# First batch: the loads behind the first query tile wait until all keys have landed

### What is the reference?

```python
# 1. local + summary attention, 8 heads of 64: |i - j| < 16, and 24 block summaries
k_sum = k.reshape(B, H, nb, 32, D).max(axis=3)
v_sum = v.reshape(B, H, nb, 32, D).mean(axis=3)
scores_l = where(mask_l, scale * q @ k.T, -1e9)
scores_s = scale * q @ k_sum.T + log(32)
x = softmax(concat([scores_l, scores_s])) @ concat([v, v_sum])
# 2. causal attention of 4 experts (top 2 by a gate), summed into x
# 3. token mixing u = x + (x.T @ U @ V).T, then out = u + relu(u @ w_ch1) @ w_ch2
```

### Which lines change?

In batch 0 the sync queue waits, after the first step's two query transfers, until the keys of the last pair have landed. All its later loads (query tiles 1 to 3, value columns, value windows) are issued behind that wait. Batch 1 is as before.

```diff
                 sp.wait_ge(queries_zeroed, Q_RING)
                 for step in range(NT + 3):
+                    if step == 1 and b == 0:
+                        sp.wait_ge(keys_loaded[PAIRS - 1], 16)
                     if step < NT:
                         t, s = step, step % Q_RING
                         if t >= Q_RING:
```

### What did one profiled run look like?

The page is one execution under the profiler, slowest core; times in us unless marked ns, Lnnn a source line. Parts: engine busy times, 40 slices in busy tenths (PEclk is TensorE's granted clock), DMA queues, the critical chain, the costliest instruction groups (busy, mean ns, idle before and its releaser), DMA issues.

```text
span 459.3 us, 8008 instructions
## 1 busy us (share of the span) xinstructions
PE 437.5 (95%) x3292; PEld 371.2 (81%) x3292; DVE 188.1 (41%) x417; ACT 167.1 (36%) x357; POOL 62.4 (14%) x63
## 2 busy tenths in 40 slices
PE   1999999999999999979999999999999999999996
PEld 1788987888889987858888888888888888888885
DVE  7687376785676366551352442311111111111110
ACT  1676147664874147771322322213111113111112
POOL 4486100000002302000543330000000000000000
PEclk9999999999999999998999999999999999999999
DMA  8994029502346053000222510002000002000002
GB/s 254 251 231 121 2 69 269 145 4 59 82 113 219 14 136 128 4 1 0 70 70 72 180 46 24 1 0 93 0 1 0 0 2 91 1 0 0 1 0 91
DMA packets 25348, 32.68 MB, mean 71 GB/s; under 512 B 14720, under 2 KB 14736, under 8 KB 25312
## 3 DMA queue, kind: packets, MB, share of 16 engines
q1 hardware_dynamic: 24656, 29.57, 22.2%
q0 software_dynamic: 656, 2.60, 1.9%
HBM read 25.87 MB, written 3.15 MB: 63 GB/s over the span
## 4 chain that ended last, share of the span: by engine, by line
PE 87%; ACT 5%; DVE 2%; DMA 2%; issue 1%; SPq 1%; ACTq 0%; DVEq 0%
PE ps L919 21%; PE ps L920 21%; PE ps L918 21%; PE ps L991 4%; PE ps L873 4%; PE ps L972 3%; PE ps L900 3%; PE ps L957 2%; ACT probs L491 2%; PE ps L886 2%; PE ps L912 2%; PE ps L959 2%; PE ps L999 1%; DMA vT<-in_v_cols 1%; SPq L297 1%
## 5 line engine op out<-in xcount | busy, mean ns | idle before, releaser
L772 DVE SCALAR_TENSOR_TENSOR h_lo<-ps,h_hi 128x512 fp32r<-128x512 f32 x48 | 33.2, 692 | 140.5 <-ACT h_hi L530 139.8
L530 ACT ACTIVATE h_hi<-ps 128x512 fp32r<-128x512 f32 x48 | 28.8, 600 | 143.1 <-PE ps L920 142.8
L920 PE MATMUL ps<-h_hi,w2b_lo 128*128 128x512 f32 x156 | 61.4, 393 | 0.0
L919 PE MATMUL ps<-h_lo,w2b_hi 128*128 128x512 f32 x156 | 61.3, 393 | 0.0
L918 PE MATMUL ps<-h_hi,w2b_hi 128*128 128x512 f32 x156 | 60.7, 389 | 0.0
L919 PE MATMUL ps<-y_lo,wf_hi 128*128 128x512 f32 x96 | 38.1, 397 | 0.0
L918 PE MATMUL ps<-y_hi,wf_hi 128*128 128x512 f32 x96 | 38.0, 396 | 0.0
L920 PE MATMUL ps<-y_hi,wf_lo 128*128 128x512 f32 x96 | 38.0, 395 | 0.0
L873 PE MATMUL ps<-k_win,q_bd 128*128 128x120 f32 x192 | 27.6, 289 | 10.4 <-DVE k_win L620 10.1
L724 DVE TENSOR_REDUCE neg_max<-ps 128x1 f32<-128x768 f32 (+5 forms) x48 | 27.7, 619 | 18.7 <-PE ps L961 17.8
L919 PEld LDWEIGHTS ps<-h_lo,w2b_hi 128*128 128x128 f32 x156 | 29.3, 188 | 7.2
(11 more groups left out here) (134 smaller groups left out, 854.5 us busy)
## 6 DMA issues: line engine op xcount, KB each, us to landing
v_win<-in_v_rows SPq DMA_DIRECT2D x24, 195.0 KB, 2.9
stage<-in_w_up SPq DMA_DIRECT2D x8, 512.0 KB, 3.8
w_stage<-in_w_down SPq DMA_DIRECT2D x16, 256.0 KB, 4.1
kT<-in_k_cols SPq DMA_DIRECT2D x8, 400.0 KB, 5.5
q_bd<-in_q_tiles SPq DMA_DIRECT2D x48, 64.0 KB, 4.2
vT<-in_v_cols SPq DMA_DIRECT2D x8, 384.0 KB, 6.3
q_b<-q_a SPq DMA_DIRECT2D x16, 192.0 KB, 3.2
out_t<-out_sb SPq DMA_DIRECT2D x12, 256.0 KB, 2.0
```

The source lines that it names most:

```text
L530: nc.scalar.activation(h_hi[:, n % 2, :], bank(4 + n % 2), ACT.Relu).then_inc(h_hi_made, 1)
L772: nc.vector.scalar_tensor_tensor(h_lo[:, n % 2, :], bank(4 + n % 2), 0.0, h_hi[:, n % 2, :], ALU.max, ALU.subtract).then_inc(h_ready, 1)
L919: mm(out, w_hi, x_lo, start=False, stop=False, skip_group_check=True)
L920: return mm(out, w_lo, x_hi, start=False, stop=stop, skip_group_check=True)
```

### What were the times without the change?

| | |
|---|---|
| time, median of 3 runs | 461.16 us (460.88 to 461.5) |
| the profiled execution | 461.09 us, its span 459.3 us |
| TensorE matmul busy | 437.5 us (95%) |
| VectorE, ScalarE, GpSimd busy | 188.1, 167.1, 62.4 us |
| DMA, mean over the span | 71 GB/s; 228 GB/s in the first 40 us |

### Faster or slower?

Change in run time: +0.69%.

| | before | with the wait |
|---|---|---|
| median of 9 runs each | 461.24 us (459.83 to 462.95) | 464.87 us (463.25 to 465.9) |
| ratio, 95% interval | | 1.0069 (1.0048 to 1.009) |
| the profiled execution, its span | 461.09, 459.3 us | 465.9, 464.1 us |

What follows compares the result with a forecast made beforehand. The prediction took TensorE as nearly always busy after batch 0's chain of loads and value sums. It summed -0.3 us from the loads and 0 plus or minus 1 from the phase to 460.9 us, range 459.4 to 462.8.

Steps and rivals of the forecast that it cites:

- keys and one query tile are 1.73 MB, so they should land at about 6.9 us: Batch 0's loads: with later loads held back, the keys land at about 6.9 us instead of being seen at 8.40.
- The start of the scores: TensorE in batch 0: the first scores start some 1.5 us earlier than 10.12 us.
- The resumption of the queue: Sync queue in batch 0: it resumes at about 6.9 instead of 4.40 us, 2.5 us later; DMA dry about 1 us.
- The landing of the value columns: Batch 0's loads behind the wait: first value columns at 11.2 us (10.62 before), last at 16 (16.85 before).
- The path to the end: Start of batch 0: last value columns, then VectorE's fourth sum, release TensorE's summary transposes at 17.96 us; sum moves 0.2 to 0.4.
- a shift of the start goes almost whole into the end: From the summary transposes on, TensorE is nearly always busy, so a shift of the start reaches the end almost whole.
- The early scores are mostly eaten by the value sums ahead of the maxima: VectorE in batch 0, working in order: row maximum moves only from 12.59 to about 12.2 us despite earlier scores.
- The phase of GpSimd's splits: GpSimd's weight splits stretch VectorE's window copies (0.35 to 1.91 us); a shifted phase gives or takes about 1 us.
- The strongest other side: Value columns land with the full 2.5 us issue delay, VectorE holds maxima back: about 463 us; slower overall had 0.28.

### Why was the prediction wrong?

The main cause of the loss: the wait took nothing off the keys and kept the queue from feeding the DMA, so the value columns came late. The last keys were seen at 8.42 us with the wait and 8.40 without; the sync queue stood 4.0 us; from 7 to 11 us the DMA moved 410 KB instead of 1060 KB; the last value columns were seen 3.4 us later (20.30 against 16.90 us), the first product with values started 3.72 us later (23.01 against 19.29 us), and the kernel took 3.2 us more (ratio 1.0069, 1.0048 to 1.009). Some 2.4 us of that stand between runs of the same granted clock (464.38 against 462.03 us on average); the other 0.8 us goes with a lower clock, whose cause stays open.

- **The step that failed: "keys and one query tile are 1.73 MB, so they should land at about 6.9 us".** It gave the whole DMA rate to the keys, as if the loads behind them had slowed them; so in its sum the loads stood with -0.3 us, where their delay is the main part of the 3.2 us lost. Measured: 8.42 us, and 8.48 us with nothing at all behind the keys. The working is off too: the rates that it names add up to 1.68 MB by 7 us, so 1.73 MB would be through at about 7.2 us. With the keys alone 1.53 MB had moved by 7 us, and 1.68 MB in the kernel before: the loads behind had used what the keys left free. The keys end unevenly. Alone, twelve of the 16 landings of the last transfer came by 7.51 us and four only at 8.37 to 8.46, while the DMA fell from 358 to 109 GB/s and its engines' mean busy share to 0.2; a wait for the whole transfer waits for the last of these. The Trainium skill, "DMA: Bandwidth & Descriptors", section "Queues, rings and completion order", says that each DMA engine takes a queue's descriptors in ring order and goes round robin between queues. The runs agree: with the value columns issued at the same time from ScalarE's queue, each queue moved about half (1.47 and 1.42 MB from 3 to 10 us) and the last keys came at 10.85 us.
- **The start of the scores**, forecast some 1.5 us earlier than 10.12 us, was 10.15 us, since the keys came no earlier.
- **The resumption of the queue.** Forecast 6.9 us, 2.5 us late; measured 8.42, 4.0 us late, by the same error.
- **The landing of the value columns.** Forecast: first at 11.2, last at 16 us. Measured: 14.58 and 20.30 us (in the kernel before 10.62 and 16.90; the prediction read 16.85). The forecast let the DMA run dry for about 1 us, where 2.2 us of its work were missing. With the second query tile and the first value columns issued ahead of the wait, the gap was mostly filled (815 KB from 7 to 11 us), the last value columns were 1.5 instead of 3.4 us late, and the time came back (ratio 1.0003, 0.9981 to 1.0026).
- **The path to the end** was named rightly: value columns, fourth sum, summary transposes. With the wait, but the value sums made from the keys, so that they need no value columns (that kernel leaves the true sums out), most of the loss vanished (ratio 1.001, 0.9985 to 1.0036). What remained, 1.58 us by the start of the expert stage (43.29 against 41.71 us), begins with the second query tile, which came 0.9 us late and for whose delay the prediction's sum has no term; the rest arose in TensorE's groups of eight score products, which ran slower in that execution (1.90 us where the kernel before took 1.12). That a shift of the start goes almost whole into the end held: with the wait and the sums moved behind the maxima, the expert stage began 3.37 us later and the profiled span was 3.4 us longer, at the same mean granted clock.
- **"The early scores are mostly eaten by the value sums ahead of the maxima"**: the first row maximum moved from 12.59 to 15.45 us instead of 12.2. This hold-back isn't what is mainly paid. With the wait and the sums moved behind the maxima, the scores ran ahead and the kernel took as long as with the wait alone (ratio 1.0074, 1.0045 to 1.0103). That order makes the four sums late in its own way, so up to about 1 us for the hold-back isn't excluded.
- **The phase of GpSimd's splits**, given 1 us either way, is small: from the first product with values to the start of the expert stage it was 22.42 us before, 22.22 with the wait and 22.0 to 22.5 in five other variants.
- **The strongest other side** was about 463 us, if the value columns land with the full delay of their issue and VectorE then holds the maxima back. Its condition came true: issued 3.9 us late, the first value columns were seen 4.0 us late. It was sized with a delay of 2.5 us, and the hold-back that it names is the smaller part of the loss.

### What carries over to other kernels?

Before moving a load out of the way of another, see whether they share a queue: here a load behind the keys in the same queue cost them little or nothing (8.40 us with the other loads behind, 8.48 alone), and holding it back only emptied the DMA. Waiting in the issuing queue for a transfer to land in full costs the tail of that transfer plus the time until the next data flows; keep enough issued ahead of the wait to fill it (here 0.5 MB filled most of it). To move a load ahead, the thing to try is an earlier place in the queue's order; no run here did.

### What did the runs show of the hardware?

- The last keys' transfer, with nothing behind the keys, landed unevenly: twelve of its 16 landings came by 7.51 us, the last four at 8.37 to 8.46. With the wait, and one query tile behind the keys, it was twelve by 7.63 us and four at 8.11 to 8.40.
- In the kernel before, one queue with the keys and what stood behind them moved 230 to 371 GB/s between 2 and 7 us; two queues at once moved 395 to 420 GB/s from 3 to 10 us. More bandwidth was to be had, but the wrong loads got it: the keys, on which the scores wait, came 2.45 us later.
- Over whole executions of the kernel before, those with a mean granted clock of 0.996 took 462.03 us on average (16 runs), those with 1.000 took 460.64 (12 runs): 1.4 us.
- With the wait, TensorE stood from 14.98 to 17.39 us, and then its granted clock fell to half (1.2 of 2.4 GHz) from about 18.5 to 21.9 us. Columns: us, then busy time of PE, PEld, DVE, ACT, POOL, the granted clock, DMA share, GB/s:

```profile
18.00:20.00 2.00, 2.00 (x13) 1.85 (x12) 1.58 (x4) 1.27 (x5) 0.00 (x0) 0.62 1.16 214
20.00:22.00 2.00, 2.00 (x11) 1.72 (x11) 1.35 (x4) 1.33 (x5) 1.61 (x3) 0.53 1.13 226
```

A scores' group of 8 products took 1.90 us there, 1.12 at full clock, and TensorE reached the summary transposes 0.4 us after the fourth sum had ended (21.57 against 21.17 us), so the drop can have cost no more than about that there. With the sums behind the maxima a longer wait of TensorE (2.92 us, up to 21.59) was not followed by a drop, and the time was the same.
